# Other times for the weight loads of the first mixture in a fused attention and mixture kernel

## The diff under test

The 16 parts keep their size and form. Before, a part goes with each step but every sixth, from step 4 to step 22, expert by expert (`w1`, `w1`, `w2`, `w2`). After, the eight `w1` parts go with the even steps 6 to 20, three `w2` parts with steps 21 to 23, and five `w2` parts behind the last values' load, ahead of the loads of experts 4 to 7.

```diff
-            def load_first(n):
-
-                e, part_of = divmod(n, 4)
-                half = part_of % 2
-                if part_of < 2:
+            def load_first(part, e, half):
+
+                if part == 1:
                     cols = slice(half * KD * F // 2, (half + 1) * KD * F // 2)
                     sp.dma_start(w1_first[:, e].rearrange("p k f -> p (k f)")[:, cols], w1v[e][:, cols]).then_inc(pre_in, 16)
                 else:
...
-            taken = 0
             for n in range(NRAW, end):
                 load_raw(n)
                 if n < KVN:
                     load_nat(n)
-                if taken < 4 * GE and n % 6 != 1:
-                    load_first(taken)
-                    taken += 1
+                if n >= 6 and n % 2 == 0 and n < 6 + 4 * GE:
+                    load_first(1, *divmod(n // 2 - 3, 2))
+                elif n > KVN:
+                    load_first(2, *divmod(n - KVN - 1, 2))
                 if n > NV:
                     load_v(n - 1)
             load_v(end - 1)
-            assert taken == 4 * GE, taken
+            for n in range(end - KVN - 1, 2 * GE):
+                load_first(2, *divmod(n, 2))
             sp.wait_ge(kv_done, KVN)
             sp.dma_start(w1_of[GE + 3].rearrange("p k f -> p (k f)"), w1v[GE + 3]).then_inc(w1_in[3], 16)
```

## What the kernel has to compute

```python
for t in range(S):
    cur = np.einsum('bhd,bhe->bhde', u[None] * kt, vt)
    y[:, :, t] = np.einsum('bhd,bhde->bhe', rt, state + cur)
    state = w[None, :, :, None] * state + np.einsum('bhd,bhe->bhde', kt, vt)
...
logits = x @ phi                          # 3072 x 32
d = softmax of logits over the tokens; c = softmax over the slots
slot_input = d.T @ x
for e in range(E):                        # E = 8, 4 slots each
    h = np.maximum(slot_input[e] @ w1[e], 0.0)   # w1[e]: 384 x 1024
    slot_out[e] = h @ w2[e]                      # w2[e]: 1024 x 384
x = c @ slot_out
...
```

## Where the time went without the edit

| | |
|---|---|
| Time, median of 3 | 333.4 us (331.18 to 333.44) |
| Profiled execution, its own time | 329.13 us |
| Its span | 327.4 us |
| TensorE busy | 304.0 us (93%) |
| VectorE busy | 186.2 us (57%) |
| Chain that ended last | TensorE 84%, VectorE 7%, issue 4%, DMA 2% |
| First layers (L1201) on the chain | from 152.40 us, 10.53 us |
| Parts of 768 KB, `w1` / `w2`, median to landing | 9.1 / 8.9 us |

### Its profile

One profiled execution on the slowest core, in us unless ns is written; L12 is line 12 of the kernel. 1 busy time (PEld: TensorE's weight loads), 2 busy tenths in 40 slices (PEclk: granted clock), 3 DMA queues, 4 the chain that ended last, 5 costly groups with the idle time before them and its releaser, 6 DMA issues.

```text
span 327.4 us, 8737 instructions
## 1 busy us (share of the span) xinstructions
PE 304.0 (93%) x3240; PEld 251.7 (77%) x3241; DVE 186.2 (57%) x442; ACT 82.7 (25%) x171; POOL 56.6 (17%) x54
## 2 busy tenths in 40 slices
PE   7699999898978999789999887999999999999995
PEld 7488777686865877565455656699999999999994
DVE  4689886979877597574122680543525252433533
ACT  1022312132212222331122460523122222222220
POOL 2685524453524330000000000000000000000000
PEclk9789999999998999999999875999999999999999
DMA  6999999999998739746920049900202011020202
GB/s 172 281 305 310 279 267 275 259 269 300 287 274 226 259 98 309 275 185 240 425 107 2 1 154 386 402 22 2 96 0 96 0 52 44 0 96 0 96 0 96
DMA packets 26367, 56.87 MB, mean 174 GB/s; under 512 B 4832, under 2 KB 17632, under 8 KB 25312
## 3 DMA queue, kind: packets, MB, share of 16 engines
q1 hardware_dynamic: 25440, 55.13, 54.5%
q10 hardware_dynamic: 896, 1.31, 1.5%
HBM read 46.99 MB, written 9.44 MB: 172 GB/s over the span
## 4 chain that ended last, share of the span: by engine, by line
PE 84%; DVE 7%; issue 4%; DMA 2%; SPq 1%; ACT 1%; DVEq 0%; ACTq 0%
PE ps L1326 10%; PE ps L1324 10%; PE ps L1325 10%; PE ps L1012 8%; PE ps L1068 8%; PE ps L1091 4%; PE ps L1032 4%; PE ps L1099 3%; PE ps L1307 3%; PE ps L1220 3%; PE ps L1201 3%; PE ps L1080 3%; PE ps L1044 3%; PE ps L987 3%; DMA raw<-rT 2%
## 5 line engine op out<-in xcount | busy, mean ns | idle before, releaser
L803 DVE SCALAR_TENSOR_TENSOR h_lo<-ps,h_hi 128x512 fp32r<-128x512 f32 x48 | 32.6, 690 | 64.3 <-ACT h_hi L959 64.3
L1326 PE MATMUL ps<-w_hi,h_lo 128*128 128x384 f32 x192 | 64.8, 337 | 0.0
L1325 PE MATMUL ps<-w_lo,h_hi 128*128 128x384 f32 x192 | 64.7, 337 | 0.0
L1324 PE MATMUL ps<-w_hi,h_hi 128*128 128x384 f32 x192 | 64.7, 337 | 0.0
L959 ACT ACTIVATE h_hi<-ps 128x512 fp32r<-128x512 f32 x48 | 28.0, 598 | 79.9 <-PE ps L1307 75.0
L528 POOL TENSOR_TENSOR kt<-raw,dec_k 128x512 f32<-128x512 f32 x24 | 33.4, 1392 | 56.1 <-DMA raw<-rT 39.1
L1325 PEld LDWEIGHTS ps<-w_lo,h_hi 128*128 128x128 f32 x192 | 36.1, 188 | 1.5
L1324 PEld LDWEIGHTS ps<-w_hi,h_hi 128*128 128x128 f32 x192 | 36.0, 188 | 1.0 <-issue 0.2
L1326 PEld LDWEIGHTS ps<-w_hi,h_lo 128*128 128x128 f32 x192 | 36.1, 188 | 0.0
L1012 PE MATMUL ps<-rt,kt 48*128 48x128 f32 x384 | 29.8, 293 | 4.0 <-issue 2.7
L627 DVE TENSOR_TENSOR at<-ps,mask 128x1024 f32<-128x1024 f32 x24 | 29.3, 1220 | 4.4 <-PE ps L1012 4.4
(11 more groups left out here) (175 smaller groups left out, 377.4 us busy)
## 6 DMA issues: line engine op xcount, KB each, us to landing
w_first<-w1a SPq DMA_DIRECT2D x8, 768.0 KB, 9.1
w_first<-w2a SPq DMA_DIRECT2D x8, 768.0 KB, 8.9
a_slot<-w1a SPq DMA_DIRECT2D x4, 1536.0 KB, 7.1
x_slot<-w2a SPq DMA_DIRECT2D x3, 1536.0 KB, 11.0
out<-x SPq DMA_DIRECT2D x1, 4608.0 KB, 18.5
out<-x SPq DMA_DIRECT2D x24, 192.0 KB, 1.9
kn<-k_nat SPq DMA_DIRECT2D x20, 192.0 KB, 6.9
raw<-kT SPq DMA_DIRECT2D x40, 96.0 KB, 5.8
```

What stands on the lines that cost most here:

```text
L803: dve.scalar_tensor_tensor(out=h_lo[f % HB][:], in0=bank[4 + f % HB], scalar=0.0, in1=h_hi[f % HB][:].bitcast(F32), op0=ALU.max, op1=ALU.s ...
L1324: pe.matmul(bank[t][:, 0:DM], hh, w2_hi[:, f, :], start=(f == 0), stop=False)
L1325: pe.matmul(bank[t][:, 0:DM], hh, w2_lo[:, f, :], start=False, stop=False)
L1326: last = pe.matmul(bank[t][:, 0:DM], hl, w2_hi[:, f, :], start=False, stop=(f == FT - 1))
```

## On the chip

Change in run time: -3.3%.

The changed kernel takes 320.1 us (median of 10 runs, 318.31 to 323.61) against 333.1 us before (10 runs, 328.15 to 334.95): ratio 0.967, 95% interval 0.962 to 0.972, faster. The ratio is taken over the fast runs alone, those within 1.5% of the fastest of their kernel; the medians of all runs would give 0.961. The profiled execution took 322.38 us with a span of 320.6 us. TensorE is busy 302.1 us (304.0 before).

What follows compares the result with a forecast made beforehand. The prediction took TensorE, in steps of about 4.7 us, and a full DMA system to hold the first 112 us. Its sum was 333.4 - 5.0 + 0.6 = 329.0 us, range 325.0 to 334.0.

Steps and rivals of the forecast that it cites:

- the one saving: Attention, 40 to 112 us: 4.5 us of TensorE stops and about 0.5 us of lower clock go, 5.0 us in all.
- What holds TensorE: First 112 us: stops inside runs of matmuls, 6.8 us from 40 us on, are instructions late because DMA engines are full.
- Mean load below the step's time: Attention steps: a part only with every second step from 6 to 20 lowers the mean to 1.18 MB, 4.1 against 4.7 us.
- 4.5 us of stops, two thirds of the 6.8 us: Attention, 40 to 112 us: two thirds of TensorE's 6.8 us of stops were expected to go, saving 4.5 us.
- 0.5 us for the lower clock behind the stops: Attention: matmuls run at the lower clock after a stop were expected to save about 0.5 us as stops went.
- new stops in the last steps: Last attention steps: a charge of 0.6 us for stops newly caused there by the change.
- The late burst: From 110 us to first layers: about 13 MB, 10.2 MB after the last small load, 34 us at 299 GB/s, just in time.
- The feared case: Last steps and second group's first layers: stops and late weights cost 8 us against 4 saved, 337.5 us; slower by over 1%: 0.12.

Runs made afterwards that it cites:

- second trace of after: The changed kernel run once more with no edit, for another trace: 321.4 us (one run).
- second trace of before: The kernel before run once more with no edit, for another trace: 332.1 us, ratio to before 0.9997; the traced execution took 332.87 us.

## Looking back

### Why the prediction was wrong in size and right in kind

What failed is the size of the one saving. The prediction put it at 5.0 us, 4.5 us of stops and 0.5 us of lower clock behind them. The two pairs of traces of the kernels before and after show 7.9 and 10.5 us for these two terms ahead of the first layers (the one stop of after taken off), and the time fell from 333.1 to 320.1 us, below the range (325.0 to 334.0 us).

The main cause of the gain: the eight second-layer parts, 768 KB each, no longer keep the DMA engines full during the attention, so TensorE's blocks of instructions arrive in time. With those parts alone moved late the kernel took 319.6 us (0.971 of before); with the change whole 320.1 us (0.967); with them put back on the odd steps (5 to 19) it took 333.7 us, with 7.8 us of stops.

- **What holds TensorE: right, and now shown.** The prediction took stops inside runs of matmuls, with nothing visible waited for, for instructions that come late behind a full DMA system (share 1.06 from 80 to 100 us). In all eight traces the stops lie on one grid of instruction numbers, 122.5 matmuls apart; with 60 matmul records added ahead of the attention they stayed there to within 3 records and so moved to other places of the program. In the first trace of before each ends 1.3 to 1.6 us behind the landing of a 16 KB instruction load. The Trainium skill, "Runtime: NRT & Kernel Launch", section "Instruction fetch mechanics", says that each engine refills its instructions in blocks of 16 KiB, 256 instructions, through a DMA queue of its own. The trace agrees: 16 KB loads, and 256 instructions for each 122.5 matmuls (122.5 matmuls, as many weight loads and 11 semaphore instructions). In the same section the Trainium skill calls the cost of crossing a boundary "mostly hidden"; here the measurement decides, with up to 2.4 us at a boundary while the DMA share is 1.06.
- **Mean load below the step's time: right, and sufficient.** The prediction had the mean at 1.18 MB, 4.1 us a step against 4.7 us of work. The share fell from 1.06 to 0.79 to 0.87 and TensorE was busy 20.00 us of each 20 from 40 to 100 us. The even spacing did not matter: with the first-layer parts at their uneven old steps the kernel was as fast. Eight parts in a row, with steps 6 to 13, did matter (325.8 us): three stops of 2.0 us in all came while the share was 1.05 to 1.06, and none at 0.53. A full system is not enough by itself, though: in the kernel before the share was 1.06 between 20 and 40 us too, and TensorE was busy 20.00 of 20 us.
- **4.5 us of stops, two thirds of the 6.8 us: mis-sized.** All 6.8 us went. At a share of 0.79 to 0.87 the stops did not shrink in proportion, they were gone, since each block landed soon enough. For new stops in the last steps the prediction charged 0.6 us, and one of 0.6 us came, at 102.9 us (one of 0.9 us at 110.1 us in the second trace of after).
- **0.5 us for the lower clock behind the stops: mis-sized most, by 3 to 10 times.** Some of the longer stops (1.6, 1.6 and 2.4 us) were followed by stretches at 1.2 GHz, 3.4 us in the first trace of before and 10.2 us in the second; at half speed these cost 1.7 and 5.1 us. With the stops, the second trace has 6.3 + 5.1 = 11.4 us, the second of after 0.9: 10.5 us, where the first layers came 10.3 us earlier (154.67 against 144.40 us). For the first pair it is 6.8 + 1.7 - 0.6 = 7.9 us, and 8.4 us were measured.
- **One trace taken for the typical run.** The trace that the sum was read from is of an execution of 329.1 us, and the saving was then taken off a median of 333.4 us. Put into that sum, the measured terms give 325.5 us from the first pair of traces and 322.9 us from the second, still above the 320.1 us. The two traces of before stand for 331 us on average, those of after for 321.9, so the traces account for about 9 of the 13 us between the medians. The rest was not traced, and its cause stays open. The mean granted clock of the runs of before, about 0.95 of 331 us, against 0.966 of 318 us after, is about 33 against 22 us at the lower level in the whole run, an estimate that makes the clock worth up to 5.7 us; it points the same way.
- **The late burst: right that it fits, with more room than reckoned.** The sum had 34 us at 299 GB/s for the last 10.2 MB. The large loads ran at 386 to 413 GB/s between 120 and 140 us, and the first layers waited for no weights (10.53 us in both). The feared case, 8 us of stops and late weights at the end against 4 us saved (337.4 us, where the prediction wrote 337.5), did not happen. From the first layers to the end the kernels are alike: 175.0 and 176.4 us before, 176.6 and 175.3 us after.

### What to carry to other kernels

Loads that are needed late should not fill the DMA engines beside a long unrolled stretch of the bounding engine: its instructions come by the same engines, and a full system (share 1.06 here) stopped it at four of eight blocks between 46 and 105 us in the second trace of before and at all eight with the second-layer parts put back, although no wait for data shows. Idle time of TensorE marked as waiting for nothing, often in the middle of a run of like matmuls and at even distances in the count of instructions, is the sign; its price is the stop and the slower clock behind it, so price both, and read more than one execution where the times spread by 2%. Prefetch at a mean rate that leaves some of the DMA time free; how the loads are spaced under that mean mattered little here, as long as they did not stand eight in a row.

### What the runs showed of the hardware

- TensorE's instructions arrived in blocks of 16 KB, each load taking 0.9 to 1.3 us in the first traces of both kernels, and after a stop work went on 1.3 to 1.6 us behind the landing in the first trace of before (1.2 to 1.7 us in all eight traces). In the changed kernel a block that landed 1.8 us ahead of its use (87.4 and 89.2 us) caused no stop. Since the load itself takes about as long with full engines as without, it is late because it starts late; what holds its start back no trace shows.
- With full engines the stops did not begin at once. In the kernel before the share was 1.06 at 304 GB/s from 20 us on, and the first stop came at 46.3 us; the load of 16 KB ahead of it landed 0.8 us before TensorE came to its place, the one before that 2.4 us.

```profile
20.00:40.00 20.00, 20.00 (x337) 16.44 (x334) 18.36 (x34) 5.92 (x14) 11.89 (x11) 1.00 1.06 304
```

- Stops of 1.6 us (first trace of before) and of 1.6 and 2.4 us (second) were followed by 3.4 to 6.8 us at a granted clock of one half, in which 16 matmuls took 1.91 us instead of 1.02. Not every such stop did this: those of 2.0 us near 93 us in the first trace and of 1.5 us there in the second were followed by none, while one of 1.1 us was followed by 3.4 us where eight first-layer parts went in a row.
- Loads of 1536 KB, with parts of 768 KB, ran at 386 to 413 GB/s with share 0.98, while the small loads of the attention with parts between them kept the engines at share 1.06 for only 263 to 304 GB/s.
